# Token lists of the experts' slots from one-hot products on TensorE, and four edits around them

## What was changed

It does five things.

1. Token lists. `ranks` now counts within one expert from 0 (`filled` starts with 0, there are no regions of memory any more). `places` splits each token's place into `line` (how many whole slots of 128) and `spot` (its place in the slot). `picked` holds the one-hot of all 24 columns. `mark_spots` makes, for each column, a 128x128 one-hot `here` of the spots. At the end `slots` gives each token its slot's number; `hit` is its one-hot over 31 slots, and `parts` holds it twice, times the token's partition and times the column's first token. `lists` on PE adds up 24 products `here`^T x `parts` in AUX, whose sum is the list of token numbers. The scatters, `buckets`, its blank writes, `give_names`, the fetch of the names and its transposes are gone.
2. The one-hots and the triangle are fp32r, so `ranks` is 8 fp32r products instead of 8 f32 ones.
3. The rows of x1 are scaled by their gate when ACT copies them, so `gate_of` and the scale at line 1314 go. For this the order of the router's steps changes: all of `gate_logits` at f = 2, `choose` f = 3, `ranks` and the exponentials f = 4, `gates` and `places` f = 5, `turn` f = 7 to 10 on PE with `turned` f = 8 to 11 on ACT, the store f = 12. `mark_spots` of tiles 0 to 2 run at f = 0 to 2 of the last tile, 3 and 4 behind the loop.
4. POOL issues the fetches of a group without a wait for the one before: it waits for group g - 1 after it has issued group g. The first 8 slots have a semaphore each.
5. `Block(no_gpsimd_drain=True)`: the exit of the block has no drain of POOL.

```diff
-CAP = NT
-NPLACE = NE * CAP
-EMPTY = NPLACE // 128
+NLIST = 8
-FIRST = 3
+FIRST = 8
+NGROUP = -(-NSLOT // GROUP)
...
-            if f == 6 + B and dt >= 1:
-                store_x1(dt - 1)
+            if f == 12 and dt >= 1:
+                store_x1(dt - 1, x1[:, :, :])
...
-        pool.wait_ge(blank_out, 32)
-        for t in range(NCH - 2):
-            give_names(t)
         pool.wait_ge(y_out, 32 * NCH)
         for e in range(2):
             for n, (w, part) in enumerate(halves):
                 pool.dma_start(we_h[:, e, part], w[e]).then_inc(hi_in[e][n], 16)
         for i in range(2 * WE // PART):
             expert_lo(i)
-        for t in range(NCH - 2, NCH):
-            give_names(t)
-        for p in range(2):
-            pool.wait_ge(given[p], 16 * B * NCH // 2)
-        pool.wait_ge(line_done, 1)
-        pool.indirect_dma_start(out=names.rearrange("n p o -> n (p o)"), out_offset=None, in_=buckets.rearrange("(n p) o -> n (p o)", p=128),
-                                in_offset=bass.IndirectOffsetOnAxis(ap=line_i[0:NS, :], axis=0),
-                                bounds_check=EMPTY, oob_is_err=False).then_inc(names_in, 16)
-        pool.wait_ge(names_in, 16)
         pool.wait_ge(x1_out, 16 * (NCH + 1))
...
-        def turned(t, b):
-            act.wait_ge(lg_done, B * t + b + 1)
+        def turned(t, b, rows=x1, bank=AUX):
+            act.wait_ge(turn_done, B * t + b + 1)
             if b == 0:
-                act.wait_ge(x1_out, 16 * t + 16)
-            act.activation(x1[:, b, :], AUX[:, 0:DM], ACT.Copy).then_inc(x1_done, 1)
+                act.wait_ge(gate_done, t + 1)
+                if t < NCH - 1:
+                    act.wait_ge(x1_out, 16 * t + 16)
+            act.activation(rows[:, b, :], bank[:, 0:DM], ACT.Copy, scale=gate[:, b:b + 1]).then_inc(x1_done, 1)
...
         def places(t):
...
+            then(dve.tensor_tensor(past[:, :, :], place[:, :].unsqueeze(2).broadcast_to([128, B, NCOL - 1]), over,
+                                   ALU.is_ge))
+            then(dve.tensor_reduce(line[:, cols], past[:, :, :], AX.X, ALU.add))
+            dve.scalar_tensor_tensor(out=spot[:, cols], in0=line[:, cols], scalar=-128.0, in1=place[:, :], op0=ALU.mult,
+                                     op1=ALU.add).then_inc(placed, 1)
+
+        def mark_spots(t):
+            dve.wait_ge(placed, t + 1)
+            n = B * t % (KD * B)
+            dve.tensor_tensor(here[t // KD][:, n:n + B, :], spots[:, :].unsqueeze(1).broadcast_to([128, B, 128]),
+                              spot[:, B * t:B * (t + 1)].unsqueeze(2).broadcast_to([128, B, 128]),
+                              ALU.is_equal).then_inc(here_done, 1)
...
+            then(dve.tensor_tensor(mine, picked[:, :, :].bitcast(F32), begin.unsqueeze(1).broadcast_to([128, NCOL, NE]),
+                                   ALU.mult))
+            then(dve.tensor_reduce(slot[:, :], mine, AX.X, ALU.add))
+            then(dve.tensor_tensor(slot[:, :], slot[:, :], line[:, :], ALU.add))
+            dve.wait_ge(up_done, NF1 * NCH)
+            for n in range(0, NCOL, NLIST):
+                cols = slice(n, n + NLIST)
+                hit = h2[1][:, 0:NLIST * NSLOT].rearrange("p (c s) -> p c s", c=NLIST)
+                then(dve.tensor_tensor(hit, slot[:, cols].unsqueeze(2).broadcast_to([128, NLIST, NSLOT]),
+                                       slot_no[:, :].unsqueeze(1).broadcast_to([128, NLIST, NSLOT]), ALU.is_equal))
+                dve.tensor_scalar(parts[:, cols, 0, :], hit, slot_p[:, :], None, ALU.mult)
+                then(dve.tensor_tensor(parts[:, cols, 1, :], hit,
+                                       first_token[:, cols].unsqueeze(2).broadcast_to([128, NLIST, NSLOT]), ALU.mult))
+                dve.sem_inc(parts_done, 1)
...
+            dve.wait_ge(listed, 1)
+            token = h2[1][:, 0:NSLOT]
+            then(dve.tensor_reduce(token, LIST.rearrange("p (o s) -> p s o", o=2), AX.X, ALU.add))
+            dve.tensor_scalar(ids[:, :], token, float(NT), None, ALU.add).then_inc(routed, 2)
...
+        def turn(t, b, bank=AUX):
+            if bank is AUX:
+                pe.wait_ge(placed, t + 1)
+                after(pe, x1_done, B * t + b)
+            for m in range(KD):
+                last = pe.transpose(bank[:, 128 * m:128 * (m + 1)], x1T[:, m, C * b:C * (b + 1)], ident[:, :])
+            last.then_inc(turn_done, 1)
+
+        def lists():
+            pe.wait_ge(here_done, NCH)
+            for c in range(NCOL):
+                if c % NLIST == 0:
+                    pe.wait_ge(parts_done, c // NLIST + 1)
+                t = c // B
+                n = c % (KD * B)
+                last = pe.matmul(LIST, here[t // KD][:, n, :], parts[:, c, :, :].rearrange("p o s -> p (o s)"),
+                                 start=c == 0, stop=c == NCOL - 1)
+            last.then_inc(listed, 1)
...
-            if dt >= 1 and 2 <= f < 2 + B:
-                turn(dt - 1, f - 2)
-                gate_logits(dt - 1, f - 2)
-            if dt >= 1 and f == 3 + B:
+            if dt >= 1 and f == 2:
+                gate_logits(dt - 1)
+            if dt >= 1 and f == 4:
                 ranks(dt - 1)
+            if dt >= 1 and 7 <= f < 7 + B:
+                turn(dt - 1, f - 7)
...
-        pool.wait_ge(routed, 1)
+        pool.wait_ge(routed, 2)
         for s in range(FIRST):
             gather(s, first_rows[s])
-        for first in (FIRST, *range(GROUP - 1, NSLOT, GROUP)):
-            end = first + GROUP - first % GROUP - 1 if first == FIRST else first + GROUP
-            for s in range(first, end):
-                gather(s, gathered)
-            pool.wait_ge(gathered, 16 * (end - FIRST))
+        for g in range(1, NGROUP):
+            for s in range(GROUP * g, min(GROUP * (g + 1), NSLOT)):
+                gather(s, group_in[g % 2])
+            if g > 1:
+                pool.wait_ge(group_in[(g - 1) % 2], 16 * GROUP * (g // 2))
+                pool.sem_inc(gathered, 1)
...
-        block = ctx.enter_context(nc.Block())
+        block = ctx.enter_context(nc.Block(no_gpsimd_drain=True))
```

More of the change, by code:

```diff
@@ L87, in dense_tiles @@
[L87 to L93, removed]
+            upper=sb("upper", [128, 128], F32R), ones=sb("ones_sq", [128, 128], F32R), back=sb("back", [128, NE]),
@@ new lines, in dense_tiles @@
+            filled=[sb(f"filled{p}", [128, NE]) for p in range(2)], lower=sb("lower", [128, NE, NE]),
+            steps=sb("steps", [128, NCOL]), spots=sb("spots", [128, 128]), slot_no=sb("slot_no", [128, NSLOT]),
+            slot_p=sb("slot_p", [128, 1]), first_token=sb("first_token", [128, NCOL]),
+            columns=[sb(n, [128, B]) for n in ("top", "total", "place")], gate=sb("gate", [128, B]),
+            past=sb("past", [128, B, NCOL - 1]),
+            line=sb("line", [128, NCOL]), spot=sb("spot", [128, NCOL]), slot=sb("slot", [128, NCOL]),
@@ L101, in sb, with front @@
+def front(nc, ctx, block, banks, routed, delta, dense, late, experts, kT_in, qT_in, k_in, v_in, beta_in, w_raw, w_gate, w1, w2, w_scratch, xT_scratch, x1_scratch,
+          ident, ids, control):
     def sb(name, shape, dt=F32):
@@ L110, in front @@
               for buf in (x1T, x1) for i in range(2)]
[L111 to L115, removed]
+    zero = h2[0][0:1, 0:DM]
+    upper, ones, back, filled, lower, steps, spots, slot_no, slot_p, first_token, gate, line, spot, slot, picked = (
+        dense[n] for n in ("upper", "ones", "back", "filled", "lower", "steps", "spots", "slot_no", "slot_p",
+                           "first_token", "gate", "line", "spot", "slot", "picked"))
     top, total, place = dense["columns"]
-    shifted, expo, chosen, rank = dense["chosen"]
+    past = dense["past"]
+    shifted, expo, equal, rank = dense["chosen"]
+    here, last_x1, parts = late["here"], late["last_x1"], late["parts"]
     kT, qT, kk, vv, sq, beta = (delta[n] for n in ("kT", "qT", "kk", "vv", "sq", "beta"))
@@ L786, in slots @@
[L786 removed]
+            need, end, begin = (free[:, 256 + NE * n:256 + NE * (n + 1)] for n in range(3))
+            slot_e = relu[1][0:1, 256:256 + NSLOT]
+            all_past = h2[0][0:1, 0:NSLOT * NE].rearrange("p (s e) -> p s e", e=NE)
+            mine = relu[1][:, 0:NCOL * NE].rearrange("p (c e) -> p c e", e=NE)
             full = filled[NCH % 2]
[L789 removed]
@@ L1203, in _, with expert_layer @@
         down(NCH - 1, NF1 - 1)
[L1204 to L1207 removed]
+        gate_logits(NCH - 1)
         pe.wait_ge(relu_done, NF1 * NCH)
[L1209 to L1212 removed]
+        for b in range(2):
+            turn(NCH - 1, b, turn_bank[b])
         ranks(NCH - 1)
[L1214 to L1221 removed]
+        for b in range(2, B):
+            turn(NCH - 1, b, turn_bank[b])
+        lists()
+def expert_layer(nc, ctx, block, banks, routed, tiles, experts, w1, w2, x1_scratch, ident, ids, control, out):
     def sem(name):
@@ L1365, in _ @@
         h_lo(0)
-        with dve.Fori(1, NSLOT - 2) as s:
+        for s in range(1, FIRST - 2):
```

(4 more changed lines are left out.)

204 lines of the change are left out of this document (81 added, 123 removed).

## What the kernel has to compute

```python
# q, k, v: (4, 8, 768, 48), beta: (4, 8, 768)
k_n = k / (norm(k) + 1e-6)
for t in range(768):                        # gated delta rule, one 48x48 state for each batch and head
    y[t] = q[t] @ state
    state += beta[t] * outer(k_n[t], v[t] - k_n[t] @ state)
x = y as 3072 tokens x 384
x = relu(x @ w_in)**2 @ w_out               # dense layer, w_in 384x2048, w_out 2048x384
logits = x @ w_gate                         # 8 experts
e = argmax(logits); gate = softmax(logits)[e]
out[token] = gate * (relu(x[token] @ w1[e]) @ w2[e])    # w1 384x1024, w2 1024x384
```

## Baseline

| | |
|---|---|
| median of 3 runs | 1056.2 us (1052.95 to 1056.57) |
| profiled execution | 1057.63 us, span 1055.4 us |
| mean granted TensorE clock | 0.923 of full speed |
| busy | PE 911.2, DVE 452.9, ACT 423.9, POOL 216.0 us |
| stages, us from the span's start | delta rule alone 0 to 104, main loop to 682, router's end and row fetch to 717, experts to 1045 |

### Its profile

One profiled execution on the slowest core, in us unless ns is written; L12 is line 12 of the kernel. 1 busy time (PEld: TensorE's weight loads), 2 busy tenths in 40 slices (PEclk: granted clock), 3 DMA queues, 4 the chain that ended last, 5 costly groups with the idle time before them and its releaser, 6 DMA issues. The chain is left out here.

```text
span 1055.4 us, 26075 instructions
## 1 busy us (share of the span) xinstructions
PE 911.2 (86%) x10405; PEld 779.1 (74%) x10406; DVE 452.9 (43%) x927; ACT 423.9 (40%) x737; POOL 216.0 (20%) x164
## 2 busy tenths in 40 slices
PE   3263999999799999999999889917969999899994
PEld 2253787788678887887888678716859899798994
DVE  6979678446634673475222212222113323223220
ACT  4132645753654457436534344302212333223331
POOL 3000000000100010001002052426555523466200
PEclk7575899999989999999999899958979999999998
DMA  7015559734963395348436986254466633452100
GB/s 301 2 33 205 202 182 366 278 122 144 204 232 144 123 266 215 124 153 247 153 111 205 376 317 223 113 150 120 113 245 240 222 143 127 157 202 83 52 14 6
DMA packets 37692, 182.39 MB, mean 173 GB/s; under 512 B 5486, under 2 KB 8852, under 8 KB 31202
## 3 DMA queue, kind: packets, MB, share of 16 engines
q1 hardware_dynamic: 30530, 145.02, 41.0%
q0 software_dynamic: 7072, 36.05, 9.6%
HBM read 154.09 MB, written 28.34 MB: 173 GB/s over the span
## 5 line engine op out<-in xcount | busy, mean ns | idle before, releaser
L727 DVE TENSOR_TENSOR h_l<-h,h_h 128x512 fp32r<-128x512 f32 x96 | 70.7, 737 | 203.9 <-ACT h_h L471 199.5
L463 ACT ACTIVATE relu<-HP 128x512 f32<-128x512 f32 x96 | 57.4, 598 | 220.1 <-PE HP L1087 217.7
L344 POOL DMA_INDIRECT buckets<-token,place_i x24 | 24.0, 999 | 548.4 <-DVE place_i L774 451.0
L1085 PE MATMUL HP<-x_h,ring 128*128 128x512 f32 x288 | 120.4, 418 | 15.2 <-issue 7.0
L1098 PE MATMUL ACC<-h_h,ring 128*128 128x512 f32 x288 | 117.9, 409 | 1.8 <-DVE h_l L727 1.8
L1087 PE MATMUL HP<-x_l,ring 128*128 128x512 f32 x288 | 115.3, 400 | 1.0 <-issue 1.0
L1086 PE MATMUL HP<-x_h,ring 128*128 128x512 f32 x288 | 115.5, 401 | 0.0
L1099 PE MATMUL ACC<-h_h,ring 128*128 128x512 f32 x288 | 113.7, 395 | 0.0
L1100 PE MATMUL ACC<-h_l,ring 128*128 128x512 f32 x288 | 113.1, 393 | 0.0
L1398 PE MATMUL HP<-we_h,xT_h 128*128 x186 | 78.9, 424 | 17.6 <-POOL we_l L1264 13.7
L1264 POOL TENSOR_TENSOR we_l<-raw_e,we_h 128x3072 fp32r<-128x3072 f32 x12 | 81.1, 6777 | 35.1 <-DMA we_h<-in_w 35.1
(11 more groups left out here) (199 smaller groups left out, 1695.3 us busy)
## 6 DMA issues: line engine op xcount, KB each, us to landing
ring<-w_scratch SPq DMA_DIRECT2D x80, 768.0 KB, 5.2
we_h<-in_w POOLq DMA_DIRECT2D x16, 1536.0 KB, 9.9
raw_e<-in_w SPq DMA_DIRECT2D x16, 1536.0 KB, 7.0
w_scratch<-ring SPq DMA_DIRECT2D x16, 768.0 KB, 4.7
kT<-in_kT SPq DMA_DIRECT2D x6, 1024.0 KB, 12.2
kk<-in_k SPq DMA_DIRECT2D x6, 1024.0 KB, 8.5
qT<-in_qT SPq DMA_DIRECT2D x6, 1024.0 KB, 12.7
vv<-in_v SPq DMA_DIRECT2D x6, 768.0 KB, 6.6
```

The costliest lines, as they stand in the source:

```text
L1085: pe.matmul(HP[n % 2][:, :], win_h[:, cols], x_h[:, k, :], start=k == 0, stop=False)
```

## Timing with the edit

Change in run time: -3.0%.

The changed kernel takes 1022.23 us (median of 4 runs, 1022.06 to 1028.16) against 1056.38 for the kernel before on the same chip: ratio 0.9697, 95% interval 0.9656 to 0.9737. 1017 was predicted, in a range of 1008 to 1034. The profiled execution took 1022.33 us with a span of 1020.6, so the span is 34.8 shorter. The experiments ran later, on three chips on which the kernel before took 1050.3 to 1052.1; there times are compared by their ratios to it. One of the six runs of the repetition, 1032.5 us, fell in a slower state of the chip and is left out of its ratio.

The account below looks back on a forecast made before the run. TensorE, busy 911.2 of 1055.4 us, was taken as the bound, so only its work and waits could move the time. Terms summed to -39.0, from 1057.6 to 1018.6 us, or 1017 against the median; range 1008 to 1034.

Parts of the forecast that it names:

- Ranks in fp32r: In five tiles of the loop, `ranks` takes 8 records instead of 16, 0.8 us less each: 4.0 us less.
- The turned columns: In the loop, PE waits 0.48 us for ACT's copy before fifteen transposes: 7.2 us more, bounds 0 to 15.
- router steps on DVE earlier: DVE's router steps, two or three blocks earlier, lie beside PE's work: taken as nothing, uncovered under 2 us a tile.
- Rival 5: Slower than before: fifteen new short waits in the loop let the clock fall, 51 us more, 1068 us; chance 3%.
- The ring: Without scatters, a 7.0 us wait and 2.4 of half clock go, and 3.3 of 6.5 us ring waits around 597 and 611.
- The junction: Between dense layer and experts, lists made on PE let POOL's first row fetch start 10.4 us earlier; bounds 6.2 to 12.4.
- rival 4: At the junction, the lists are slow: 24 products at 0.4 us or more, 4 to 5 us, 1022 us; chance 8%.
- POOL without halts: Row fetches run 1.30 us apart unhalted, so slot 5 starts sooner at fuller clock: 10.5 us less, bounds 0 to 12.4.
- rival 3: POOL's row fetches are held anyway: 7.85 us of halts stay, PE idles, the clock falls, 1028 us; chance 7%.
- The drain: At the kernel's end, POOL's exit drain goes: 8.5 us less, bounds 0 and 8.5.
- Rival 2: The drain's time stays, in another wait at the end or outside the span: 8.5 us, 1026 us; chance 12%.
- Rival 1: Loop DMAs are slow from queries, keys and store loading at once, not scatters: 12.7 us stay, 1030 us; chance 25%.

Follow-up runs that it names:

- the repetition: The changed kernel itself run once more, without an edit: 1020.04 us for the five runs that count, ratio 0.9712 to the kernel before.
- e2_logits_2_2: Changed kernel with a tile's gate logits in two halves, blocks 2 and 3, and later router steps one block later: 1016.89 us, ratio 0.9685.
- e12_late_512B: Changed kernel plus four scatters of 128 512-byte rows for each of tiles 0 to 3, at the end of the next tile's block 9: 1028.66 us, ratio 0.9787.
- e11_late_8B: Changed kernel plus four scatters of 128 8-byte rows for each of tiles 0 to 3, at the end of the next tile's block 9: 1033.75 us, ratio 0.9823.
- e4_halts: Changed kernel, but POOL waits after each of the first three groups of eight row fetches until it has landed: 1035.66 us, ratio 0.9847.
- e5_drain: Changed kernel with POOL's drain at the block's exit put back: 1031.3 us, ratio 0.9809.
- e3_spread_all: Changed kernel with gate logits one column a block in blocks 2 to 5, copies in their transposes' block, other router steps later: 1018.13 us, ratio 0.9673.

## Looking back

### Why the prediction was right, and where its terms were off

The direction, the place of each gain and the time hold: 1018.6 against 1022.33 for the profiled executions. That it came within 4 us is in part luck: the term that was missed, 8.1 more, is half paid by ring waits that gave 3.9 more than was put down. By its terms:

- **Ranks in fp32r, -4.0**: 0.88 us a tile against 1.70, five times: -4.1. Right.
- **The turned columns, +7.2**: fifteen waits of 0.39, 5.9 in the list; taken away, 8.7 went. Right in mechanism and inside its bounds of 0 to 15.
- **Missed: the logits in one run.** The prediction took "router steps on DVE earlier" as nothing and did not look at PE's own step, which the change gathers from four blocks into one. The clock fell to half behind it with PE never idle. Splitting them gave 8.1 us back in the blocks concerned. This is the term that was not in the sum. Rival 5 had a clock that falls in the loop, but through the short waits; e2_logits_2_2 keeps all fifteen waits (5.9 us), and over blocks 8 to 11 of all five tiles its clock is 1.00. So rival 5 is out.
- **The ring, -9.4 and -3.3.** The stall of tile 1 went (block 12: 11.40 to 4.21, -7.2), but the 2.4 us of clock behind it did not: block 13 took 8.75 and now 8.95, over 291 to 299 the clock was 0.79, and it fell behind the wait of 1.65 in `beside_blocks`. Around 600 all went: blocks 14 and 15 of tile 4 and block 0 of tile 5 took 21.93 us and now 12.51, -9.4. Sum -16.6 against -12.7. "A load that must still pass" was right; taking half of the 6.5 us was the mis-sized term. It also left out the low clock behind these waits, which went with them: the prediction read "only waits of 7 and 9.6 us are followed by a low clock", but in the kernel before the clock was 0.52 over 597.3 to 603.3, behind a ring wait of 3.53 (its row stands below). e12_late_512B and e11_late_8B bring ring waits of 3.62 and 7.30 back, by the place of the scatters and the size of their rows.
- **The loop** was to end 9.5 us earlier on the trace and ended 6.4 earlier, 1.4 of it before the loop's first block, for which I have no cause. The four terms above give -3.9 in the loop, where -5.0 was measured. Block 13 of tile 3 is another -2.7 (9.11 to 6.45 us); the remaining +1.6 is spread over blocks and not taken apart.
- **The junction, -10.4**: 29.44 us from loop's end to the first row fetch became 19.90, -9.5. The list's 24 products took the 5.3 predicted, 0.22 apart, so rival 4 is out. `ranks` there took from 680.36 to 682.08, 1.7 and not 1.0, since its four products of 8 columns came 0.25 apart instead of 0.12, and it waited 0.55 for DVE.
- **POOL without halts, -10.5**: no halt, 39.2 us, so rival 3 is out, and e4_halts puts 8.5 on them. From the first fetch to slot 6's transposes it was 73.7 us (711.29 to 784.97) and is 64.7, so 9.0 less. The wait before slot 5 was to be 1.8 and is 5.08, since PE was ready sooner than I had it: its slots 1 to 4 came 9.58 apart, and 10.3 to 11.2 in the kernel before. And 5.08 us was enough for a low clock: 5.83 us for the 18 products against 4.3. The 2.7 us of clock were thus only 1.2.
- **The drain, -8.5**: -8.6 from last copy to end. By e5_drain 6.4 of them are the drain; the other 2 hang on its having been longer in the kernel before. Rival 2 is out.
- **Rival 1** (DMAs slow for another cause) is out for the rate, by 8 against 512 bytes, and half alive for the price: where the rows fell decided what they cost, and no run brought the stall of tile 1 back.

The row of the kernel before that the prediction's reading of the clock passed over:

```profile
597.31 0.80 PE L1085 MATMUL HP<-x_h,ring 128*128 128x512 f32 x1 [3.53 <-DMA ring<-w_scratch]
```

The Trainium skill says, in DMA: Bandwidth & Descriptors (Specifications), that below 512 bytes a DMA engine reads, changes and writes back; 194 against 366 GB/s over 366 to 372 fits that such rows are dear, while no run shows the reading itself. The Trainium skill, on the same page (Queues, rings and completion order), has an engine go round its queues packet by packet. That small rows would then take next to nothing from large ones was my conclusion and not the page's, and the same rows speak against it. The Trainium skill, in TensorE: Matmul & The Clock Gate (A second HAM failure mode), has the clock swing by frequent micro-idles in another kernel; fifteen waits of 0.39 us did not do it here.

### What to carry to other kernels

When a change gathers a small step that was spread over several blocks, look at PE's clock behind it, not only at the step's own time. Where a transfer runs at the full rate for tens of microseconds, look at when it starts and what is issued ahead of it on its queue: here four scatters of 8-byte rows put an idle time of 3.5 us in front of the fetch, on top of their own. A copy that frees a buffer for the next block belongs in the block that fills the buffer, ahead of the next block's long work, not behind it.

### What the runs showed of the hardware that I had not expected

- The granted clock fell to half (0.51 over 327.8 to 331.2) while PE was busy without a gap, behind 24 products of 8 columns, and did so in 28 of 36 such tiles; with 12 and then 12 a block apart, or 6 a block, in none of 16.
- Waits of 0.39 us, fifteen of them, moved no clock; but taking them away gave 0.58 each. Waits of 1.65, 3.53 and 5.08 us were each followed by the half clock.
- Three DVE operations on two operands of 128x512 took 5.15 us beside an elementwise operation of POOL, and 1.90 without one (e3_spread_all and the changed kernel).
- Scatters of 128 rows of 8 bytes took the DMAs from 366 to 194 GB/s over 6 us, at engines as busy (1.10 and 0.99); without scatters the same 6 us had 339, so rows of 512 bytes took nothing from the rate.
- POOL's drain took 8.48 us in one kernel and 6.44 in another; what its length hangs on was not tried.
